# A second buffer for the middle column, another order of loads, and the last output stored bank by bank

**Profiler page.** How to read it: one execution, slowest core, us unless ns; L and a number is a source line. 1 busy time by engine, 2 the same in 40 slices (tenths; PEclk the granted TensorE clock), 3 DMA queues, 4 the chain that set the end, 5 groups by cost and what they waited for, 6 DMA issues and landing times.

```text
span 966.7 us, 11987 instructions
## 1 busy us (share of the span) xinstructions
PE 941.6 (97%) x4028; PEld 758.9 (78%) x4028; DVE 760.5 (79%) x1124; ACT 580.8 (60%) x953; POOL 404.7 (42%) x374
## 2 busy tenths in 40 slices
PE   6899999999979999999999999999999999999998
PEld 3458888878768888878888888888888888888886
DVE  5989999799689899899767867776677687668664
ACT  3558667667566666668755654655565556556544
POOL 4959777768656666579313320310031031012000
PEclk9999999999989999999999999999999999999999
DMA  9361111011110010000200020020001002001001
GB/s 348 141 220 51 33 55 33 18 58 33 53 46 22 11 44 1 11 1 12 108 12 1 1 86 0 1 86 1 1 22 64 1 1 86 1 1 43 1 1 44
DMA packets 22566, 42.28 MB, mean 44 GB/s; under 512 B 4068, under 2 KB 18276, under 8 KB 21736
## 3 DMA queue, kind: packets, MB, share of 16 engines
q1 hardware_dynamic: 22504, 41.51, 12.2%
HBM read 27.09 MB, written 14.41 MB: 43 GB/s over the span
## 4 chain that ended last, share of the span: by engine, by line
PE 89%; DVE 4%; POOL 3%; DMA 1%; ACT 1%; issue 1%; SPq 0%; DVEq 0%; ACTq 0%
PE PS L540 29%; PE PS L541 29%; PE PS L542 29%; PE PS L501 2%; DVE PS L980 1%; PE PS L532 1%; DMA u_mid<-mid_scratch 1%; ACT neg L768 1%; DVE a_sb L973 1%; DVE h L991 1%; DMA w_raw<-w_in_dram 1%; POOL g_lo L1109 1%; POOL folded L1095 0%; POOL folded L1079 0%; POOL ab L1087 0%
## 5 line engine op out<-in xcount | busy, mean ns | idle before, releaser
L540 PE MATMUL PS<-g_lo,wo_hi 128*128 128x502 f32 x768 | 300.1, 391 | 1.7 <-DVE x L947 1.2
L542 PE MATMUL PS<-g_hi,wo_hi 128*128 128x502 f32 x768 | 299.9, 391 | 0.0
L541 PE MATMUL PS<-g_hi,wo_lo 128*128 128x502 f32 x768 | 299.7, 390 | 0.0
L1109 POOL TENSOR_TENSOR g_lo<-h,g_hi 128x502 fp32r<-128x502 f32 x192 | 243.3, 1289 | 118.6 <-ACT g_hi L773 118.5
L793 ACT ACTIVATE h<-h 128x502 f32<-128x502 f32 x192 | 118.5, 617 | 159.4 <-DVE h L1008 159.4
L1008 DVE TENSOR_TENSOR h<-part,PS 128x502 f32<-128x502 f32 x192 | 125.7, 676 | 80.7 <-PE PS L542 73.8
L768 ACT ACTIVATE neg<-PS,slope 128x502 f32<-128x502 f32 x192 | 129.8, 680 | 89.9 <-DVE PS L980 86.4
L540 PEld LDWEIGHTS PS<-g_lo,wo_hi 128*128 128x128 f32 x768 | 144.9, 189 | 33.4 <-issue 2.6
L541 PEld LDWEIGHTS PS<-g_hi,wo_lo 128*128 128x128 f32 x768 | 145.2, 189 | 30.0
L542 PEld LDWEIGHTS PS<-g_hi,wo_hi 128*128 128x128 f32 x768 | 144.9, 189 | 30.1
L1003 DVE TENSOR_TENSOR g_lo<-h,g_hi 128x502 fp32r<-128x502 f32 x192 | 133.5, 714 | 21.7 <-ACT g_hi L799 21.4
(11 more groups left out here) (101 smaller groups left out, 933.0 us busy)
## 6 DMA issues: line engine op xcount, KB each, us to landing
xin<-xfold_dram SPq DMA_DIRECT2D x6, 1032.0 KB, 9.2
out_dram<-stage SPq DMA_DIRECT2D x12, 502.0 KB, 3.1
x_scratch<-x SPq DMA_DIRECT2D x5, 1004.0 KB, 3.9
xr<-x_scratch SPq DMA_DIRECT2D x5, 1004.0 KB, 6.2
stage<-w_out_dram SPq DMA_DIRECT2D x16, 256.0 KB, 3.0
uv_scratch<-uv_out SPq DMA_DIRECT2D x4, 753.0 KB, 5.2
uv<-uv_scratch SPq DMA_DIRECT2D x6, 502.0 KB, 3.1
w_raw<-w_in_dram SPq DMA_DIRECT2D x8, 256.0 KB, 7.7
```

The costliest lines, as they stand in the source:

```text
L540: nc.tensor.matmul(dst, a_hi, b_lo, start=first, stop=False)
L541: nc.tensor.matmul(dst, a_lo, b_hi, start=False, stop=False)
L542: last = nc.tensor.matmul(dst, a_hi, b_hi, start=False, stop=final)
L1109: nc.gpsimd.tensor_tensor(g_lo[:, i, s, :], h[:, i, s, :], g_hi[:, i, s, :].bitcast(F32), ALU.subtract).then_inc(lo1_done, 1)
```

**Old kernel.**

| what | value |
|---|---|
| device time, median of three (lowest to highest) | 970.09 us (968.86 to 970.09) |
| the profiled execution: its own time, and its span in the trace | 968.5 us, 966.7 us |
| TensorE busy, matmuls | 941.6 us (97%), 4028 |
| VectorE busy | 760.5 us (79%) |
| ScalarE busy | 580.8 us (60%) |
| GpSimd busy | 404.7 us (42%) |
| mean granted TensorE clock | 0.996 of full speed |
| granted clock from 272 to 276 us | 0.50 |
| granted clock from 192 to 200 and from 250 to 268 us | 1.00 |
| DMA, mean over the span | 44 GB/s |
| start of the last matmul | 962.18 us |
| last PSUM copy (VectorE, line 1060) | from 962.61 us, 0.68 us long |

**Reference program.**

```python
x: (2, 3008, 256)
X = np.fft.fft(np.fft.fft(x, axis=1), axis=2).real.reshape(6016, 256)
# layer 1: w_in (256, 2048), w_out (2048, 256), alpha (2048)
h = X @ w_in1
g = np.maximum(h, 0.0) + alpha * np.minimum(h, 0.0)
y = g @ w_out1
# layer 2: same shapes
h = y @ w_in2
g = h * (1.0 / (1.0 + np.exp(-h)))
out = g @ w_out2
```

**Change tried.** It does three things. A tile `u_mid2` is laid over the last seventh of `X_hi`, and even chunks from the third on (chunks 2 and 4, counted from 0) use it for the middle column while odd ones use `u_mid`; the semaphore is split in two accordingly. The middle column of chunk 2 is loaded without a wait, behind the u and v of that chunk; from chunk 3 on the load waits for the last reading two chunks back; the order of `next_uv`, `next_mid` and `store_x3` in SyncE's queue changes to suit. The last chunk's output is copied by VectorE (first tile of each half) and ScalarE (second tile), each on a semaphore of its own bank, and stored in four transfers in place of two.

```diff
--- before.py
+++ after.py
@@ -123,7 +123,11 @@
         g_hi = sb("g_hi", [P, 2, 2, CW], F32R)
         g_lo = sb("g_lo", [P, 2, 2, CW], F32R)
         x3 = sb("x3", [P, KT, 2, CW], F32)
-        X_hi = sb("X_hi", [P, OPS, CW], F32R)
+        x_region = ExitStack()
+        X_hi = sb("X_hi", [P, OPS, CW], F32R, x_region)
+        x_region.close()
+        sb("X_front", [P, (OPS - 1) * CW], F32)
+        u_mid2 = sb("u_mid2", [P, CW], F32)
         X_lo = sb("X_lo", [P, OPS, CW], F32R)
         A_hi = sb("A_hi", [P, FP, OPS, P], F32R)
         A_lo = sb("A_lo", [P, FP, OPS, P], F32R)
@@ -132,7 +136,7 @@
             return (uv_hi[:, :, :], uv_lo[:, :, :]) if c % 2 else (X_hi[:, 0:2], X_hi[:, 2:4])
 
         def mid_of(c):
-            return x3[:, 0, 0, :] if c == 0 else u_mid[:, :]
+            return x3[:, 0, 0, :] if c == 0 else u_mid[:, :] if c % 2 else u_mid2[:, :]
 
         PS = ctx.enter_context(nc.psum_tensor("PS", [P, 8, 512], F32))
 
@@ -147,7 +151,7 @@
         sin_in = [sem(f"sin_in{j}") for j in range(ST)]
         x_in = [sem(f"x_in{j}") for j in range(XB)]
         stage_moved = [sem(f"stage_moved{j}") for j in range(4)]
-        uv_in, mid_in, g_mid_in = sem("uv_in"), sem("mid_in"), sem("g_mid_in")
+        uv_in, g_mid_in, mid_in = sem("uv_in"), sem("g_mid_in"), [sem(f"mid_in{j}") for j in range(2)]
 
         signs_step, signs_done = sem("signs_step"), sem("signs_done")
         eo_done, eo2_done, eo2_read = sem("eo_done"), sem("eo2_done"), sem("eo2_read")
@@ -179,7 +183,8 @@
         C11_done, C12_done, C21_done, C22_done = (sem(f"C{k}_done") for k in (11, 12, 21, 22))
         M_free = [U1_done, C11_done, U2_done, U3_done, C22_done, C12_done, C21_done]
         silu_done, hi2_done, lo2_done, y2_done = sem("silu_done"), sem("hi2_done"), sem("lo2_done"), sem("y2_done")
-        out_act, out_dve, out_stored = sem("out_act"), sem("out_dve"), [sem(f"out_stored{s}") for s in range(2)]
+        out_act, out_stored = sem("out_act"), [sem(f"out_stored{s}") for s in range(2)]
+        tail_done, tail_act, tail_dve = sem("tail_done"), sem("tail_act"), sem("tail_dve")
 
 
         def slots(c, f):
@@ -398,7 +403,7 @@
                              ).then_inc(uv_in, 16)
 
             def load_mid(c):
-                sp.dma_start(mid_of(c), mid_chunks[bass.ds(c, 1), :].broadcast_to([P, CW])).then_inc(mid_in, 16)
+                sp.dma_start(mid_of(c), mid_chunks[bass.ds(c, 1), :].broadcast_to([P, CW])).then_inc(mid_in[c % 2], 16)
 
             store_round(2)
             store_round(3)
@@ -426,7 +431,8 @@
                 load_uv(c)
 
             def next_mid(c):
-                sp.wait_ge(a_copied, slots(c - 1, FT - 1))
+                if c > 2:
+                    sp.wait_ge(a_copied, slots(c - 2, FT - 1))
                 load_mid(c)
 
             def store_x3(c):
@@ -441,35 +447,42 @@
                 sp.dma_start(xr[:, :, :, :], x3_dram[ORDER[j]]).then_inc(xr_in, 16)
 
             def store(c):
-                for s in ((0, 1) if c < NC - 1 else (1, 0)):
-                    sp.wait_ge(out_act, 2 * c + (2 if s == 0 and c == NC - 1 else 1 if c == NC - 1 else s + 1))
-                    if c == NC - 1:
-                        sp.wait_ge(out_dve, 2 - s)
+                for s in range(2):
+                    sp.wait_ge(out_act, 2 * c + s + 1)
                     sp.dma_start(out[ORDER[c], s].rearrange("(t p) n -> p t n", p=P),
                                  stage[:, 2 * s:2 * s + KT, 0:CW]).then_inc(out_stored[s], 16)
+
+            def store_tail():
+                for s, t, by_act, by_dve in ((1, 0, 0, 1), (1, 1, 1, 0), (0, 0, 0, 2), (0, 1, 2, 0)):
+                    if by_act:
+                        sp.wait_ge(tail_act, by_act)
+                    if by_dve:
+                        sp.wait_ge(tail_dve, by_dve)
+                    sp.dma_start(out[ORDER[NC - 1], s, t * P:(t + 1) * P], stage[:, 2 * s + t, 0:CW]
+                                 ).then_inc(out_stored[s], 16)
 
             load_blocks(0)
             load_blocks(1)
             next_uv(2)
+            next_mid(2)
             load_blocks(2)
             load_blocks(3)
             store_x3(0)
             load_blocks(4)
             next_uv(3)
             load_blocks(5)
-            next_mid(2)
+            next_mid(3)
             store_x3(1)
             load_blocks(6)
             load_blocks(7)
             next_uv(4)
+            next_mid(4)
+            store_x3(2)
             for n in range(4):
                 load_wo2(n)
-            next_mid(3)
-            store_x3(2)
+            next_mid(5)
             next_uv(5)
-            next_mid(4)
             store_x3(3)
-            next_mid(5)
             load_wo2(4)
             load_wo2(5)
             sp.wait_ge(ab_done, halves(NC - 1, FT - 1, 1))
@@ -483,9 +496,9 @@
                     store(c - 1)
                 if 1 <= c < NC - 1:
                     load_xr(c + 1)
-            store(NC - 1)
+            store_tail()
             for s in range(2):
-                sp.wait_ge(out_stored[s], 16 * NC)
+                sp.wait_ge(out_stored[s], 16 * (NC + 1))
 
         @block.tensor
         def _(pe):
@@ -617,7 +630,8 @@
                 hi, lo = g_set(n)
                 w = slice((2 * p + f) * D + t * P, (2 * p + f) * D + (t + 1) * P)
                 three(PS[:, 2 * s + t, 0:CW], wo2_hi[:, w], wo2_lo[:, w], hi[:, f, s, :], lo[:, f, s, :],
-                      first=(p == 0 and f == 0), final=(p == FP - 1 and f == 1), done=y2_done if t == KT - 1 else None)
+                      first=(p == 0 and f == 0), final=(p == FP - 1 and f == 1),
+                      done=tail_done if n == NC * FP - 1 and f == 1 else y2_done if t == KT - 1 else None)
 
             def pair(n):
                 if n == 0:
@@ -747,12 +761,11 @@
                 nc.scalar.activation(x3[:, 0, s, :], PS[:, 2 * s, 0:CW], ACT.Copy).then_inc(x3_act, 1)
 
             def evacuate_out(c, s):
-                tiles = KT if c < NC - 1 else 1
-                act.wait_ge(y2_done, 4 * FP * c + 4 * (FP - 1) + (2 * (s + 1) if c < NC - 1 else 4 - s))
+                act.wait_ge(y2_done, 4 * FP * c + 4 * (FP - 1) + 2 * (s + 1))
                 if c == 0:
                     act.wait_ge(wo2_lo_done, N_WO)
                 act.wait_ge(out_stored[s], 16 * c)
-                nc.scalar.activation(stage[:, 2 * s:2 * s + tiles, 0:CW], PS[:, 2 * s:2 * s + tiles, 0:CW], ACT.Copy
+                nc.scalar.activation(stage[:, 2 * s:2 * s + KT, 0:CW], PS[:, 2 * s:2 * s + KT, 0:CW], ACT.Copy
                                      ).then_inc(out_act, 1)
 
             def phase(c):
@@ -841,8 +854,10 @@
                 phase(c)
             for n in range(NC * FP):
                 pair(n)
-            evacuate_out(NC - 1, 1)
-            evacuate_out(NC - 1, 0)
+            for s, k in ((1, 2), (0, 4)):
+                act.wait_ge(tail_done, k)
+                act.wait_ge(out_stored[s], 16 * (NC - 1))
+                nc.scalar.activation(stage[:, 2 * s + 1, 0:CW], PS[:, 2 * s + 1, 0:CW], ACT.Copy).then_inc(tail_act, 1)
 
         @block.vector
         def _(dve):
@@ -966,7 +981,7 @@
                     i, at = f % 2, c * FT + f
                     set_ = 4 + 2 * i
                     if f == 0:
-                        dve.wait_ge(mid_in, 16 * (c + 1))
+                        dve.wait_ge(mid_in[c % 2], 16 * (c // 2 + 1))
                         if c == 0:
                             dve.wait_ge(g_mid_in, 16 * FT)
                     dve.wait_ge(ab_done, halves(c, f, 0))
@@ -1054,10 +1069,10 @@
                 phase(c)
             for n in range(NC * FP):
                 pair(n)
-            for s in (1, 0):
-                dve.wait_ge(y2_done, 4 * FP * NC - s)
+            for s, k in ((1, 1), (0, 3)):
+                dve.wait_ge(tail_done, k)
                 dve.wait_ge(out_stored[s], 16 * (NC - 1))
-                nc.vector.tensor_copy(stage[:, 2 * s + 1, 0:CW], PS[:, 2 * s + 1, 0:CW]).then_inc(out_dve, 1)
+                nc.vector.tensor_copy(stage[:, 2 * s, 0:CW], PS[:, 2 * s, 0:CW]).then_inc(tail_dve, 1)
 
         @block.gpsimd
         def _(pool):
```

**After the run.** New time over old: 0.989, so faster.

The changed kernel takes 958.82 us (median of four runs, 958.61 to 959.35) against 969.48 us for the kernel before, measured with it; the ratio is 0.989, with a 95% interval of 0.988 to 0.991. The profiled execution took 959.35 us with a span of 957.5 us, 9.2 us less than before. TensorE's busy time is nearly the same (940.1 us, 1.5 us less); 7.7 of the 9.2 us are time in which it did nothing.

A forecast was written before the change was run, and what follows sets the result against it. TensorE, busy for 97% of the span, was taken to set the pace, stopping only where VectorE hands it work late. Stops and slow clock: 1.8 + 5.5 + 3.1 = 10.4; 970.1 - 10.4 - 0.5 = 959.2 us, range 956.5 to 963.5.

The forecast's parts named there:

- The two stops vanish: TensorE's waits behind the middle-column loads of chunks 2 and 3 go, saving 1.8 and 5.5 us.
- The low clock behind the second stop has a price of its own: After TensorE's second stop, fourteen matmuls start in 6.28 us at clock 0.50 instead of 3.2 us; another 3.1 us goes.
- Issued when the buffer has just come free: Middle-column loads for chunks 2 and 3, at 190.80 and 262.51 us, were said to go out as their buffer came free.
- VectorE keeps up: With neither column wait left, VectorE, 79% busy, has the slack to keep up with TensorE.
- some 40 us to spare: The later load of u and v for chunk 5 still has some 40 us of slack.
- How early the columns are loaded: Chunk 2's middle column loads some 25 us before its use, chunk 3's at about 191 us, 70 us early.
- The output, 0.5 us: At the end, the last copy falls to 0.6 us and the store behind it halves from 502 KB; 0.5 us in all.

**Why the prediction was right, and where its reason was not.**

The measured time, 958.82 us, lies 0.4 us from the forecast of 959.2 us. The kernel did become faster, by 10.7 us (from 969.48 us, the time of the kernel before measured with it) where 10.9 was forecast; that the two agree so closely is in part luck, since the stops gave somewhat more than their terms and the output gave nothing that can be measured. **The main cause is the place of two loads in SyncE's queue.** All loads are issued in program order, and those of the middle columns of chunks 2 and 3 stood behind weight loads that wait for GpSimd. They were issued 3.8 and 8.0 us after their buffer had come free, VectorE waited 4.5 and 9.0 us for them, and TensorE stopped. With only these two loads moved, and one buffer as before, the kernel took 958.13 us, where the kernel before took 968.7 us on the same chip. With only the second buffer added it took 969.17 us.

- **The two stops vanish: right.** The forecast took 1.8 and 5.5 us for them, and held that nothing else would stop TensorE there. Between the first matmul of the second product and the last of all, the time fell by 11.1 us against 10.4 forecast. The difference is small terms that were left out: a gap between starts is longer than the idle time in brackets, and the first matmul behind a stop is slower. At the first boundary the gaps and the slower first matmuls come to 2.3 us in place of 1.8; at the second the gap comes to 5.7 in place of 5.5.
- **The low clock behind the second stop has a price of its own: right, but it is not a constant.** It was put at 3.1 us, from fourteen matmuls that start about 0.42 us apart at a granted clock of 0.50, in place of 0.23 us at full clock. With the load of chunk 3's column put back behind the weight loads, so that only the second stop returned, the kernel took 966.80 us: 8.0 us more than the changed one and 8.7 us more than the one with only two loads moved, which was timed beside it. The stop alone would be 5.5 us. But the slow stretch held fourteen, eleven, seven and seven matmuls in the four traces that have the stop (one each of four kernels), worth 3.1, 2.5, 1.7 and 1.7 us. The shorter stops of the first boundary, 0.8 and 1.3 us beyond the pace of 0.23 us, left the granted clock at 1.00. The Trainium skill, page "TensorE: Matmul & The Clock Gate", Part 1, says of the start of a kernel that the number of slow matmuls varies between runs of the same kernel, 6, 11 or 14. These traces show such a variation behind a stop in mid-kernel, between kernels whose code at that place is the same; none shows it between runs of one.
- **"Issued when the buffer has just come free": wrong, and this is the step of the reasoning that failed.** The forecast gave the gain to the second buffer, which lets a load go out before the old column has been read. VectorE's last readings ended at 187.0 and 254.6 us, the issues were at 190.80 and 262.51 us; the buffer had long been free. The number survived because the change does both things, and the reordering carries all of it. Had the change been the buffer alone, the same reasoning would have forecast 10 us for nothing. The check was in the chain that ended last: GpSimd's `A_lo` and two issues of another line stand between TensorE's last matmul and the load. The Trainium skill, page "DMA: Bandwidth & Descriptors", section "Anatomy of one DMA — SWDGE (gpsimd) path", says that a wait on a semaphore happens on the issuing sequencer before dispatch and that DMA engines do not wait. SyncE's queue is not the path of that section, but the traces agree: with only the second buffer added, the load of chunk 3 was issued at 264.86 us, right behind the transfers that waited for GpSimd, although nothing of its own held it.
- **VectorE keeps up: right.** It is 80% busy, and at both boundaries it waits 0.3 us for TensorE. The later load of u and v for chunk 5 (319.38 in place of 307.08 us) held nobody; ScalarE is the first to read it, at 359.43 us, so the forecast's "some 40 us to spare" was right.
- **How early the columns are loaded: one right, one not.** That of chunk 3 was issued at 192.21 us, as forecast. That of chunk 2 was to be some 25 us ahead of its use and was 90 us ahead (101.81 against 191.74 us). It made no difference.
- **The output, 0.5 us: not found.** From the last matmul to the end took 4.5 us before and 5.0 us after, but 4.3 to 5.0 us over six traces, with no difference between the two kinds that stands out of the spread. The last copy is 0.59 us in place of 0.68 us, and the last of the four stores is issued 0.2 us sooner behind the last matmul than the last of the two was. From there to the end took 3.0 to 3.7 us, and half the size did not shorten it: with two stores it was 3.0 to 3.4 us.

The first stop alone was not put back, but two traces price it. The one with only the second stop and the one with both stops and the new output have the same slow stretch of seven matmuls and second stops within 0.1 us of each other; between the first matmul of the second product and the last of all they take 890.49 and 892.98 us. The difference, 2.5 us, less that 0.1, agrees with the 2.3 us of the gaps in the trace of before.

**What to carry to other kernels.**

When a load is on the critical chain, ask two times of it: when its buffer came free, and when it was issued. If they differ, look at what stands ahead of it in its queue. Here moving two loads ahead of waits that they did not need was the whole remedy (958.13 against 968.7 us), and a second buffer at the same point of the queue brought nothing (969.17 us). Price a stop of TensorE of some 5 us with the slow matmuls behind it, as a range: here they were 7 to 14, worth 1.7 to 3.1 us.

**What the runs showed that was not expected.**

One buffer was enough. With only the two loads moved, a middle column lands in 3.0 to 3.3 us, which is about what VectorE has to do between its last reading in one chunk and the first in the next, so that it waited for the column 0.4 us in all. In the kernel before the two late ones took 3.7 and 4.6 us to land, right behind the weight loads; so up to 1.5 us of VectorE's waits came from a slower landing. What slowed it was not tested.

Two kernels with different memory plans, different orders and different outputs, the changed one and the one with two loads moved, agree within 0.01 us over 883.8 us of the trace. What differs between their traces is the time up to layer 1's second product and the end. That first stretch varies by itself: the second product starts between 67.26 and 69.55 us over six traces, and no edit changes the order of what runs ahead of it.

Taking out the first stop and leaving the second gave 1.9 us (966.80 against 968.7 us), near the 2.3 us that the traces put on it, which is 0.2% of the time. The ten runs of that kernel spread over 2.9 us and the 19 of the kernel before, with both stops, over 2.4 us; the four runs of the changed kernel, with neither, spread over 0.7 us, and the four with only the two loads moved over 1.2 us. The varying length of the slow stretch (1.7 to 3.1 us) would account for about half of the 2.9 us; the rest is open.
